# GpSimd adds its own two products, and the logits run in four 32-column tiles

### What is the reference?

```python
# stage 1: x (4, 3584, 192), weight_gen (4, 3584, 8 heads, 7 taps), group = 24
w = np.exp(weight_gen - np.max(weight_gen, axis=-1, keepdims=True))
w = w / (np.sum(w, axis=-1, keepdims=True) + 1e-09)
out = np.einsum('bshk,bskhg->bshg', w, x_unf)      # x_unf: the 7 tokens up to s, in 8 groups of 24
# stage 2: N = 14336 tokens, phi (192, 32)
logits = x @ phi
d = np.exp(logits - logits.max(0, keepdims=True))
d /= d.sum(0, keepdims=True) + 1e-09
slot_input = d.T @ x                               # then w1, relu, w2 of 8 experts
c = softmax(logits over the 32 slots)
x = c @ slot_out
# stage 3: logits x @ w_gate, the best expert of 8 for each token, relu(x @ w1[e]) @ w2[e], scaled
```

### What was edited?

GpSimd adds its two products of a chunk into one (`pool_add`), and TensorE transposes and sums that one at the start of the next step, as the last term of the chunk; in the last chunk both products are still taken singly. So TensorE takes six terms of a chunk instead of seven. The logits' contraction over 192 values, which was laid out in three blocks for two halves of 64 columns (with zeros in `phi_sb`), is laid out in two blocks for four tiles of 32 columns. The turned exponentials go from bank 7 to bank 6, so that the slot sums are alone in theirs, and ScalarE waits for both transposes at once. The chunk maximum is written to a column of bank 3. VectorE takes the maximum and its update together ahead of product 2, and the gather of the slot sums behind product 2 instead of ahead of product 1. Three filler matmuls of the last step are gone.

```diff
--- before.py
+++ after.py
@@ -95,7 +95,7 @@
         ident = place("ident", [P, P])
         ones = place("ones", [P, P])
         row0 = place("row0", [P, P])
-        phi_sb = place("phi_sb", [P, 3, 2 * M])
+        phi_sb = place("phi_sb", [P, 4, M])
         wg_sb = place("wg_sb", [DH, 2, 2 * E])
         rank_i = place("rank_i", [P, B * E], I32)
         rank = place("rank", [P, B * E])
@@ -104,7 +104,6 @@
         rep = place("rep", [M, P])
         repT = place("repT", [P, M])
         part = place("part", [P, B])
-        cmx = place("cmx", [P, 1])
         neg_max = place("neg_max", [P, 2])
         neg_q = place("neg_q", [P, B])
         neg_top = place("neg_top", [M, 1])
@@ -183,9 +182,10 @@
         p_wr = bank[3][:, J * H * KV:J * H * (KV + 1)]
         p_back = [bank[4], bank[5]]
         p_misc = bank[7]
-        p_logT, p_L = bank[6][:, 0:2 * P], bank[6][:, 2 * P:4 * P]
-
-        p_dT, P_S = p_misc, p_misc[:, 2 * P:2 * P + D + 1]
+        p_logT, p_L = bank[6][:, 0:2 * P], bank[6][:, 0:2 * P]
+
+        p_dT, P_S = bank[6][:, 2 * P:4 * P], p_misc[:, 2 * P:2 * P + D + 1]
+        p_cmx = bank[3][:, BK - 1:BK]
         P_Q, P_TOP = bank[5][0:M, 0:B], bank[5][:, B:B + 1]
         p_y = bank[0:B]
         p_h = [bank[4], bank[5]]
@@ -203,7 +203,7 @@
         w_in = [sem("w_in0"), sem("w_in1")]
         w_max, w_sub, w_ex, w_sum, w_rec, w_norm = (sem(n) for n in ("w_max", "w_sub", "w_ex", "w_sum", "w_rec", "w_norm"))
         tap, last_tap = sem("tap"), sem("last_tap")
-        pool_tap, pool_last = sem("pool_tap"), sem("pool_last")
+        pool_tap, pool_last, pool_add = sem("pool_tap"), sem("pool_last"), sem("pool_add")
         term = sem("term")
         eps_set, phi_set, one_set = sem("eps_set"), sem("phi_set"), sem("one_set")
         w_two, x_ps, xb_ps = sem("w_two"), sem("x_ps"), sem("xb_ps")
@@ -246,6 +246,10 @@
 
             return not isinstance(c, int) or 0 <= c < C
 
+        def final(c):
+
+            return isinstance(c, int) and c == C - 1
+
         def drain(c):
 
             return isinstance(c, int) and c == C
@@ -294,10 +298,10 @@
 
             load(0, 0)
             sp.wait_ge(phi_set, 1)
-            sp.dma_start(phi_sb[:, 0, 0:M], phi[0:P, :]).then_inc(ph_in, 16)
-            sp.dma_start(phi_sb[0:D - P, 1, 0:M], phi[P:D, :]).then_inc(ph_in, 16)
-            sp.dma_start(phi_sb[D - P:P, 1, M:2 * M], phi[0:2 * P - D, :]).then_inc(ph_in, 16)
-            sp.dma_start(phi_sb[:, 2, M:2 * M], phi[D - P:D, :]).then_inc(ph_in, 16)
+            sp.dma_start(phi_sb[:, 0, :], phi[0:P, :]).then_inc(ph_in, 16)
+            sp.dma_start(phi_sb[0:D - P, 1, :], phi[P:D, :]).then_inc(ph_in, 16)
+            sp.dma_start(phi_sb[D - P:P, 2, :], phi[0:2 * P - D, :]).then_inc(ph_in, 16)
+            sp.dma_start(phi_sb[:, 3, :], phi[D - P:D, :]).then_inc(ph_in, 16)
             load(1, 1)
             sp.dma_start(wg_sb[:, :, 0:E], wg_d).then_inc(wg_in, 16)
             sp.dma_start(wg_sb[:, :, E:2 * E], wo_d).then_inc(wg_in, 16)
@@ -314,7 +318,7 @@
             for c in range(4 + E, C):
                 load(c, c % 2)
 
-            sp.wait_ge(term, (K - 1) * C)
+            sp.wait_ge(term, KV * (C - 1) + K - 1)
             sp.wait_ge(x_ps, NB * C)
             sp.dma_start(sw1b[:, :, :, :], sw1_d[:, E // 2:E]).then_inc(sw1b_in, 16)
 
@@ -393,7 +397,7 @@
                     pool.wait_ge(w_two, c + 1)
                     wait_for(pool, x_ps, NB * (c - 1))
                 else:
-                    wait_for(pool, term, (K - 1) * c)
+                    wait_for(pool, pool_add, c)
                 xs = x_raw[:, par, k * D:k * D + JD].rearrange("p (a g) -> p a g", g=G)
                 ws = w_pool[:, par, :, k - KV:k - KV + 1].broadcast_to([P, J * H, G])
                 nc.gpsimd.tensor_tensor(prod[:, dst, :].rearrange("p (a g) -> p a g", g=G), xs, ws, ALU.mult).then_inc(pool_tap if k == KV else pool_last, 1)
@@ -403,6 +407,11 @@
                 if not last:
                     w_shift(c + 1, 1 - par)
                 pool_product(c, par, KV + 1, KV + 2)
+                if last:
+                    return
+                pool.wait_ge(pool_tap, c + 1)
+                pool.wait_ge(pool_last, c + 1)
+                nc.gpsimd.tensor_tensor(prod[:, KV + par, :], prod[:, KV + par, :], prod[:, KV + 2, :], ALU.add).then_inc(pool_add, 1)
 
             sums(0, 0, False)
             sums(1, 1, False)
@@ -508,11 +517,10 @@
                         nc.scalar.activation(alpha[:, 1 - par:2 - par], old, ACT.Exp, scale=-1.0, bias=new).then_inc(al_sb, 1)
                     x_evac(c - 1, 1 - par, 2)
                     x_evac(c - 1, 1 - par, 3)
-                    act.wait_ge(dT_ps, c)
+                    act.wait_ge(log_ps, c)
                     wait_for(act, s_ps, c - 1)
                     nc.scalar.copy(dx[:, :].rearrange("p (h i x) -> p i h x", h=2, i=2),
                                    p_dT[:, 0:JM].rearrange("p (i h x) -> p i h x", h=2, i=2)).then_inc(dx_sb, 1)
-                    act.wait_ge(log_ps, c)
                     nc.scalar.copy(logit[:, bass.ds((c - 1) * J, J), :].rearrange("p (h i j) m -> p i h (j m)", h=2, i=2),
                                    p_L.rearrange("p (i h x) -> p i h x", h=2, i=2)).then_inc(log_sb, 1)
                 if drain(c):
@@ -673,11 +681,17 @@
                     pe.wait_ge(tap, (KV - 1) * c + k + 1)
                 else:
                     pe.wait_ge(last_tap, c + 1)
-                add_term(c, k, k == 0, k == KV - 1)
-
-            def pool_term(c, par, k):
-                pe.wait_ge(pool_tap if k == KV else pool_last, c + 1)
-                add_term(c, KV + par if k == KV else KV + 2, False, False)
+                add_term(c, k, k == 0, k == KV - 1 and final(c))
+
+            def pool_term(c, par):
+                pe.wait_ge(pool_add, c + 1)
+                add_term(c, KV + par, False, True)
+
+            def pool_products(c, par):
+                pe.wait_ge(pool_tap, c + 1)
+                add_term(c, KV + par, False, False)
+                pe.wait_ge(pool_last, c + 1)
+                add_term(c, KV + 2, False, False)
 
             def back(c, i):
                 if i == 0:
@@ -692,11 +706,12 @@
                 wait_for(pe, logT_sb, c)
                 wait_for(pe, log_sb, c)
                 blocks = xcT[:, :].rearrange("k (h i r p) -> k h i r p", h=2, i=2, r=3)
-                for r in range(3):
-                    pe.wait_ge(xT_sb, NB * (c + 1))
-                    for h in range(2):
-                        mm = nc.tensor.matmul(p_logT[h * 2 * M:(h + 1) * 2 * M, :], phi_sb[:, r, :], blocks[:, h, :, r, :],
-                                              start=(r == 0), stop=(r == 2))
+                pe.wait_ge(xT_sb, NB * (c + 1))
+                for a in range(2):
+                    for q in range(4):
+                        h, jj = q // 2, q % 2
+                        mm = nc.tensor.matmul(p_logT[q * M:(q + 1) * M, :], phi_sb[:, 2 * jj + a, :], blocks[:, h, :, jj + a, :],
+                                              start=(a == 0), stop=(a == 1))
                 mm.then_inc(logT_ps, 1)
 
             def keep_warm(n, to=bank[3]):
@@ -708,11 +723,8 @@
             def logit_rows(c):
 
                 pe.wait_ge(dT_sb, c + 1)
-                wait_for(pe, s_sb, c)
-                wait_for(pe, log_sb, c)
                 for half in range(2):
                     mm = nc.tensor.transpose(p_dT[:, half * P:(half + 1) * P], dT[:, half, :], ident[:, :])
-                mm.then_inc(dT_ps, 1)
                 for half in range(2):
                     mm = nc.tensor.transpose(p_L[:, half * P:(half + 1) * P], logT[:, half, :], ident[:, :])
                 mm.then_inc(log_ps, 1)
@@ -720,6 +732,7 @@
             def slot_sums(c, par):
 
                 pe.wait_ge(dx_sb, c + 1)
+                wait_for(pe, s_sb, c)
                 for i in range(2):
                     for q in range(4):
                         j = 4 * (q // 2) + 2 * i + q % 2
@@ -728,6 +741,8 @@
                 mm.then_inc(s_ps, 1)
 
             def step(c, par):
+                if live(c - 1) and not drain(c):
+                    pool_term(c - 1, 1 - par)
                 if live(c - 2):
                     slot_sums(c - 2, par)
                 if live(c - 1):
@@ -743,14 +758,12 @@
                 if live(c - 1):
                     back(c - 1, 2)
                     back(c - 1, 3)
-                if drain(c):
-                    keep_warm(3)
                 if live(c - 1):
                     logit_rows(c - 1)
                 if live(c):
-                    pool_term(c, par, KV)
                     tap_term(c, 3)
-                    pool_term(c, par, KV + 1)
+                    if final(c):
+                        pool_products(c, par)
                     tap_term(c, 4)
                 if drain(c):
 
@@ -973,10 +986,7 @@
                         dve.wait_ge(halo_set, 2)
                         dve.wait_ge(halo_z, nb - 2)
```

(20 more changed lines are left out.)

### Where does the old version spend its time?

One profiled execution on the slowest core, in us unless ns is written; L12 is line 12 of the kernel. 1 busy time (PEld: TensorE's weight loads), 2 busy tenths in 40 slices (PEclk: granted clock), 3 DMA queues, 4 the chain that ended last, 5 costly groups with the idle time before them and its releaser, 6 DMA issues.

```text
span 588.9 us, 13228 instructions
## 1 busy us (share of the span) xinstructions
PE 559.6 (95%) x4338; PEld 516.4 (88%) x4338; DVE 441.9 (75%) x927; ACT 290.9 (49%) x674; POOL 124.1 (21%) x91
## 2 busy tenths in 40 slices
PE   1999999999999978899999999999999999999995
PEld 1888999999988834589999999999999999999995
DVE  6778888888877866267777777777777777777775
ACT  2134334433343444256556655665566556655662
POOL 5545444445555023220000000000000000000000
PEclk9999999999999998999999999999999999999999
DMA  6558544445540180301100100001000100010011
GB/s 238 166 170 241 184 165 164 162 162 171 195 152 11 26 190 2 107 1 43 41 27 27 41 39 27 27 39 41 27 27 36 44 27 27 35 45 27 27 39 45
DMA packets 20520, 48.04 MB, mean 82 GB/s; under 512 B 2063, under 2 KB 13071, under 8 KB 18830
## 3 DMA queue, kind: packets, MB, share of 16 engines
q1 hardware_dynamic: 20494, 47.71, 24.6%
HBM read 36.69 MB, written 11.01 MB: 81 GB/s over the span
## 4 chain that ended last, share of the span: by engine, by line
PE 88%; DVE 5%; ACT 2%; issue 2%; DMA 1%; POOL 0%; SPq 0%; ACTq 0%; DVEq 0%; POOLq 0%
PE bank L880 29%; PE bank L663 21%; PE bank L882 13%; PE bank L869 9%; PE bank L698 4%; PE bank L688 3%; PE bank L842 2%; PE bank L860 2%; PE bank L705 2%; ACT xcT L481 1%; PE bank L726 1%; DMA w2e<-in_moe_w 1%; PE bank L813 1%; DVE rsm L1042 1%; PE bank L714 1%
## 5 line engine op out<-in xcount | busy, mean ns | idle before, releaser
L880 PE MATMUL bank<-w2s,h_hi 128*128 128x384 f32 x896 | 266.1, 353 | 0.0
L882 PE MATMUL bank<-w2s,h_lo 128*128 128x192 f32 x896 | 224.3, 250 | 0.0
L1240 DVE SCALAR_TENSOR_TENSOR h_lo<-bank,h_hi 128x512 fp32r<-128x512 f32 x224 | 154.8, 692 | 50.0 <-ACT h_hi L612 45.6
L612 ACT ACTIVATE h_hi<-bank 128x512 fp32r<-128x512 f32 x224 | 135.4, 605 | 98.0 <-PE bank L869 94.9
L882 PEld LDWEIGHTS bank<-w2s,h_lo 128*128 128x128 f32 x896 | 170.4, 190 | 9.3
L880 PEld LDWEIGHTS bank<-w2s,h_hi 128*128 128x128 f32 x896 | 169.0, 189 | 0.1
L663 PE MATMUL bank<-ident,prod 128*128 128x128 f32 x1176 | 135.6, 273 | 0.0
L663 PEld LDWEIGHTS bank<-ident,prod 128*128 128x128 f32 x1176 | 129.0, 140 | 5.1 <-issue 5.0
L982 DVE TENSOR_TENSOR prod<-x_raw,bank 128x1536 f32<-128x1536 f32 x70 | 121.9, 1744 | 0.3 <-DVE x_raw L1114 0.2
L399 POOL TENSOR_TENSOR prod<-x_raw,w_pool 128x1536 f32<-128x1536 f32 x28 | 79.2, 2829 | 93.5 <-DVE w_pool L963 73.9
L869 PE MATMUL bank<-cT,gs 128*128 128x512 f32 x224 | 94.6, 423 | 0.1
(11 more groups left out here) (131 smaller groups left out, 449.2 us busy)
## 6 DMA issues: line engine op xcount, KB each, us to landing
x_raw<-in_x SPq DMA_DIRECT2D x13, 1344.0 KB, 5.7
out<-y_all SPq DMA_DIRECT2D x28, 384.0 KB, 2.4
sw<-in_moe_w SPq DMA_DIRECT2D x8, 768.0 KB, 7.5
w_raw<-in_weight_gen SPq DMA_DIRECT2D x14, 224.0 KB, 7.3
sw1a<-in_moe_w SPq DMA_DIRECT2D x4, 768.0 KB, 11.2
sw1b<-in_moe_w SPq DMA_DIRECT2D x1, 3072.0 KB, 17.2
x_raw<-in_x SPq DMA_DIRECT2D x1, 768.0 KB, 5.8
w1e<-in_moe_w SPq DMA_DIRECT2D x2, 384.0 KB, 4.8
```

Source lines behind the costliest of these rows:

```text
L612: nc.scalar.activation(h_hi[:, fc % 4, :], p_h[fc % 2][:, :], ACT.Relu).then_inc(hi_sb, 1)
L880: nc.tensor.matmul(p_y[s][:, 0:2 * D], h_hi[:, fc % 4, s * P:(s + 1) * P], w2s[:, fc, :], start=(fc == 0), stop=False)
L882: mm = nc.tensor.matmul(p_y[s][:, D:2 * D], h_lo[:, fc % 4, s * P:(s + 1) * P], w2s[:, fc, 0:D], start=False, stop=(fc == FC - 1))
L1240: nc.vector.scalar_tensor_tensor(h_lo[:, fc % 4, :], p_h[fc % 2][:, :], 0.0, h_hi[:, fc % 4, :].bitcast(F32), ALU.max, ALU.subtract).then_ ...
```

### How long did it take before?

| | |
|---|---|
| time, median of 3 runs | 591.18 us (590.82 to 593.4) |
| the profiled execution: its time, its span | 590.69 us, 588.9 us |
| busy over the span: TensorE, VectorE, ScalarE, GpSimd | 559.6, 441.9, 290.9, 124.1 us |
| VectorE product, 128x1536 (70 of them) | 1744 ns each |
| GpSimd product, 128x1536 (28 of them) | 2829 ns each |
| granted TensorE clock, by 40 slices | 9 tenths or more in all but one, 8 there (slice 15) |

### What was predicted before the run?

The prediction took a loop of waits of 12.05 us a chunk to bound the changed kernel's chunk loop. Gains of 16.2 (middle chunks), 1.3 (first), 0.45 (last) and about 1 us (drain), 19 in all, gave 572.5 us, range 569 to 579.

### What happened to the run time?

New time over old: 0.9725, so faster.

The changed kernel took 575.74 us as the median of 4 runs (571.55 to 577.12), the kernel before 591.0 us (590.27 to 593.4, 4 runs). The ratio is 0.9725 with a 95% interval of 0.9673 to 0.9776: faster. The medians lie 15.3 us apart, 2.6% of the time before. The profiled execution took 574.55 us with a span of 572.7 us, 16.2 us less than the span before.

A forecast was written before the change was run, and what follows sets the result against it.

The forecast's parts named there:

- GpSimd's add: In each chunk, GpSimd's add of its two products was to take about 2.8 us, as a product does.
- a loop of waits, not an engine: In the chunk loop, waits through logits, maximum and product 4 were to set a chunk, a little above TensorE's 11.6 us.
- 11.6 us for TensorE alone: TensorE's own work in a chunk, after losing 1.35 us of transposes and about 0.45 us of logits.
- the size of that loop: Chunk loop: the waits were to sum to 12.05 us, gaining 1.35 on each of twelve middle chunks, 16.2 us.
- the last one: The last chunk of the loop, which keeps both products, was to gain 0.45 us.
- The first chunk: At the start of the chunk loop, the first chunk was to gain 1.3 us.
- The drain: Behind the last chunk, the drain was to gain about 1 us by its logits and the three fillers.
- Nothing behind the loop gets faster: Behind the chunk loop, no gain in time was expected.
- The rival, VectorE stopped while GpSimd adds: In the chunk loop, GpSimd's add stops VectorE, which then needs 14.0 us a chunk: 599 us; slower had chance 0.02.

### Why was the prediction right, and where it was off?

The prediction was 572.5 us (569 to 579); the measured median is 575.74 us. In what follows a chunk is one of the 14 turns of the first stage's loop, the maximum is VectorE's maximum of a chunk's logits, and the drain is the step that empties the loop's pipeline after the last chunk. The sum of the prediction was 18.95 us of gain. The profiled executions, one of each kernel, are 16.2 us apart: 2.62 us are missing in the chunk loop and 0.58 in the start, and the drain and what follows gave 0.45 more.

- **The main cause of the gain is TensorE's lighter chunk.** The chunk loop was bound by TensorE (busy 133.66 of 133.97 us in ten chunks). The change takes two things off it: twelve of 84 transposes, because GpSimd adds its two products, and the third of three layers of the logits' matmuls (1.52 to 1.07 us). With GpSimd's add undone and all the rest kept, the kernel took 584.23 us instead of 575.74; with only the logits put back into 64 columns it took 580.08 us. A chunk went from 13.40 to 12.31 us, 0.45 of it by the logits and 0.64 by the add.
- **What was to bound the kernel afterwards was named rightly: a loop of waits, not an engine.** It runs from VectorE's product 4 over TensorE's transposes of it, the added term, the slot sums, the logits and ScalarE's copy of them to the maximum, and over products 2 to 4 back. It makes the difference between the 0.64 us a chunk that the add gave and the 1.31 us that twelve transposes take. This was shown by moving the maximum behind product 2, with no work changed: TensorE is full again (idle 0.3 us in ten chunks instead of 4.8), a chunk takes 11.64 us, the kernel 567.4 us. The prediction's 11.6 us for TensorE alone was right.
- **The step that was off is the size of that loop: 12.05 us were summed up, 12.34 measured in one chunk of the trace.** From the start of the maximum to product 4's end 7.12 us stand against 7.0. The update has to wait for the maximum, and product 2 comes behind both: it starts 0.66 us after the maximum's start, where it was 0.32 before. For these 0.34 us the prediction had 0.1; the gather cost 0.33 and not 0.4, and the 0.07 us of the update's old place fell away. From product 4's end to the slot sums, 2.82 against 2.7; to the logits 0.85 against 0.8; to their copy 1.14 against 1.15; to the maximum 0.41 against 0.4. Small terms, but each is paid in every chunk: the twelve middle chunks gave 13.59 us instead of 16.2, while the last one gave the 0.44 us that the prediction had as 0.45. From the first to the last logits the prediction had a gain of 16.65 us, the trace 14.03, and this is most of the miss.
- **The first chunk** was to give 1.3 us and gave 0.72 in the profiled execution. Its twelve transposes fewer did give 1.31 us (8.02 instead of 9.33), but the fillers ahead of them took 7.73 us instead of 7.09. With the maximum behind product 2 the same fillers took 6.84 us, and the first logits start at 28.02, 1.60 us earlier than before. So the rest of this term depends on the execution.
- **The drain** was to give 1 us and gave 1.35, by the logits and the three fillers. But the second half of w1, the soft experts' first weights, is loaded from the end of the convolution on, and lands 17.0 us after its issue (before, 17.2). TensorE began with the first half 10.78 us after that issue instead of 12.13, and then waited 2.60 us for the second instead of 1.46. The prediction did not look at this load.
- **"Nothing behind the loop gets faster" held in the profiled execution** (377.17 us against 377.27), yet the low clock moved. After the longer wait the granted clock fell to the 1.2 GHz level, and three groups of matmuls took 2.9 us longer than with the wait filled by nine more fillers (3.64, 1.97 and 2.25 us against 1.93, 1.09 and 1.92); before the change such a stretch came some 10 us later in the stage and cost 1.4 us (4.19 us for 64 matmuls that took 2.79 at the high clock), behind a wait of 2.58 us of which the changed kernel has 0.33 left. That the two sides came out even is luck. Runs of the changed kernel with a mean clock of 0.995 or 0.996 took 571.5 to 572.6 us, those with 0.992 took 574.05 to 576.26, those with 0.987 577 us. With fillers in the wait the median was 572.51 us against 574.69, and the time from the sum over the token groups to the end 374.80 us against 377.17. So the profiled execution (574.55 us, clock 0.992) misses the forecast by the loop and the start; the 1.2 us from there to the median come with the two executions at 0.987, of which there is no trace. How much of the median is clock stays open, since the intervals of the kernels with and without fillers overlap.
- **The rival, VectorE stopped while GpSimd adds (599 us), did not come.** VectorE's products took 1739 to 1755 ns with GpSimd busy for 100.42 of 123.09 us, and 1735 to 1756 ns before. The Trainium skill, SBUF — State Buffer, section "Who interferes with whom", says that a VectorE instruction with at most one SBUF input, outside its two-port modes, does not contend with GpSimd; here the products' second operand lies in PSUM, and the trace agrees. By the same page an update of the maximum with both inputs in SBUF could contend with GpSimd's reads; the change put the maximum into PSUM, and no run here shows what that is worth.
- **GpSimd's add took 3.48 us and not the 2.8 of a product.** It cost nothing: it ended at 121.50, and TensorE came to it at about 124.8 (half of its 24 transposes, 2.84 us, behind 123.37). The Trainium skill, GPSIMD Engine Reference, section "3.1 Elementwise — side-by-side cycle accounting", gives 4497 ns for an add of 2048 elements; an estimate from that page for 1536, in proportion, is 3.37 us, close to the measured one, while the products, with a broadcast operand, took 2.83 us.
- **VectorE's new order was not the main source.** Without the add the order gives nothing. With the add kept and the gather put back ahead of product 1 a chunk took 12.50 us instead of 12.31 and the loop 1.94 us more, so there it is worth 0.19 us a chunk. The median of 574.52 us does not show this, because in the profiled execution the first logits started 0.42 us earlier and the soft experts' matmuls ran at the low clock for a shorter time, by 1.27 us.

### What carries over to other kernels?

When work is taken off the engine that is full, sum up the next-longest loop of waits from row to row, with every wait of an instruction for the one just before it, and expect the gain to stop there: here 0.67 of the 1.31 us of twelve transposes stayed in the loop of each chunk. Where an engine takes a result in the middle of its own queue, put a long piece of independent work between the producer and the taker: one product moved ahead of the maximum gave 7.5 us over the 13 chunks, where the add gave 8.2. Look then at what comes next: VectorE, at 115.23 of 116.41 us. Time gained ahead of a fixed-length load turns into a wait for it, and such a wait can lower TensorE's clock for the work behind it.

### What did the runs show of the hardware?

- Four 32-column tiles of fp32 matmuls run side by side: sixteen records of 256 columns took 1.07 us, where twelve records in two 64-column tiles took 1.52 (two records an instruction). In these two cases the time goes with the number of layers, 2 against 3, and not with the number of instructions, 8 against 6.
- GpSimd adds two plain 128x1536 tiles in 3.48 us (3450 to 3486), slower than it multiplies one by a broadcast weight (2.83 us, 2817 to 2845).
- A VectorE instruction that takes the result of the one just before it starts about 0.12 us after its end (maximum 116.19 to 116.62, update 116.74), while independent ones overlap by some 0.1 us (product 2 ends at 118.60, the gather starts at 118.52).
- The granted clock fell to its 1.2 GHz level after TensorE had waited 2.60 us with little work around the wait (1.99 and 1.42 us of matmuls in two neighbouring stretches of 3 us), stayed there while TensorE was busy for 3.00 of 3.00 us and into the next stretch, and did not fall when fillers took up the wait. All six traced executions with a wait of 2.50 to 2.79 us at this place show it, and the one with 1.46 us does not show it there; a group of sixteen matmuls of 512 columns then takes 3.64 us instead of 1.92.
